# Attention scan beside two dense layers on one core: reversed heads, merged K and scores in 32-column diagonal blocks

## The chip, the core and the metric

The kernel runs on one core of a Trainium2 chip. The metric is the device time of one execution in microseconds (us), and lower is better. The core has TensorE (PE; its weight loads are listed as PEld), VectorE (DVE), ScalarE (ACT), GpSimd (POOL) and SyncE (SP), each with its own instruction stream, which it works through strictly in order. They meet through semaphores.

## What is computed

Cut to what matters, the reference is a gated linear recurrence for every batch and head, and then two dense layers over all tokens:

```
a_n = a * min(|a|, 0.999) / (|a| + 1e-6)          # complex, one per token and channel
S_t = a_n[t] * S_{t-1} + k_t v_t^T                # 48x48 complex state, 768 tokens
y_t = q_t . real(S_t)
x = y as (3072 tokens, 384)
x = (silu(x @ w_gate) * (x @ w_val)) @ w_out      # 384 -> 1536 -> 384
out = max(x @ w1, x @ w2, x @ w3) @ w_out2        # 384 -> 768 -> 384
```

There are 4 batches, 8 heads and 768 tokens, all in float32.

## The kernel before, in words

**Slots.** The attention runs in 16 slots. A slot is one quad (4 heads) of one unit (384 tokens, three chunks of 128). Phases and magnitudes of the complex factors are kept apart. The phases turn q and k beforehand; the magnitudes are left to be applied between tokens, which is a triangular product. Real and imaginary parts lie below each other in 96 partitions, so QT, KT and MT (the turned q and k and the magnitudes) are 96 x 1536 tiles: four heads by 384 tokens.

**Levels.** The scores of a 128-token chunk are built in eight levels by blocks of doubling length h. `update` (L768, on DVE) multiplies the left halves of the blocks of K and the right halves of Q by products of magnitudes; PE then multiplies K by the right halves of Q (L493, a 128-column stationary tile and 64 moving columns; L484 is the level that needs only four 32 x 32 pieces); `drain` (L787, on DVE) copies the parts of sc that belong to the level into AT under a mask (L798, L807). The four heads are two halves (hd) of two heads each, so that a slot has 16 steps S0 to S15 (level c, half hd).

**What else is in a slot.** T0 to T8 transpose turned k, magnitudes and turned q through PE (L467), and ACT copies them out (L659). K transposes the levelled K back (L503, L663), U updates the 96 x 48 states (L514), Y makes the outputs (L529, L531). For the next slot the phases are prepared in the same time: a0 and a1 on ACT (squares; logarithm, exponential and square with two table loads, L630 to L634), d0 to d6 on DVE, of which d3 (L830) gives the inverse length; then POOL normalises and multiplies twelve tokens in a chain of eleven links (L293, L294, L299 to L304); PE transposes the result ("bp", L442); POOL scans 32 blocks (L317 to L330); PE transposes that ("pre", L451); DVE applies it (c0 to c2) and POOL turns k and q (L339). The loads of a wait for that turn.

**The dense layers as fill.** Tiles of 384 tokens of the dense layers are cut into 48 pieces f0 to f47 ("fills"), 25 for the first slot of a pair, the even slot, and 23 for the second, the odd one. f0 to f23 are gate and value pieces of three matmuls each (L411): ACT takes the even ones (Silu, L584), DVE multiplies in the odd ones (L748). f24 to f26 have twelve matmuls (L418, ACT copies them, L589). f27 to f44 are the three inputs of the maximum (L425): ACT takes every third one from f27 (L598), DVE the two others (L760). f45 to f47 are the output (L432). Four PSUM banks (mo) take them in turn.

**The order.** `plan` (L85) gives each step and each fill a place in units of one fill, and each engine issues the list sorted by it. PE and ACT use the same list; on DVE the fills stand 1.15 units later (LAG). Steps that an engine has no part in drop out of its list. S steps are at 3.6 + 0.9 i, a1 at 3.2, d2 at 5.2, d3 at 6.2, bp at 11.4, pre at 17.2, K at 19.6. The first two slots have no fills and an order of their own (`early_slot`); in the last slot there are no phases to prepare, and after it one tile of the dense layers runs alone.

So around the change PE's order in an even slot is "T6 T7 T8 f3 S0 S1 f4 S2 f5 S3 f6 S4 f7 S5 f8 S6 f9 S7 f10 S8 bp f11 S9 f12 S10 S11 f13 S12 f14 S13 f15 S14 f16 S15 pre f17 f18 f19 K0 K1 K2 f20 U".

Of the kernel before, what the change touches and what calls it, by code (L numbers as in the profile page):

```python
# [23 lines left out]
U32 = mybir.dt.uint32  # L24
# [4 lines left out]
P = 128  # L29
# [20 lines left out]
LEVELS = 8  # L50
HALF = CH // 2
# [16 lines left out]
SC_SLOT = 9  # L68
# [5 lines left out]
N_DVE, N_DVE_PHASE, N_TURN, N_CHAIN = (14, 13), 9, 39, 24  # L74
# [10 lines left out]
def plan(moe, lag=0.0):  # L85
# [6 lines left out]
    att += [(3.6 + 0.9 * i, ("S", i)) for i in range(2 * LEVELS)]  # L92
# [12 lines left out]
def early_slot(p):  # L105
# [5 lines left out]
    att += [(9.5 + 1.7 * i, ("S", i)) for i in range(2 * LEVELS)]  # L111
# [13 lines left out]
def program(nc, q, k, v, a_re, a_im, wg, wv, wo, w1, w2, w3, wo2, out):  # L125
    ctx = ExitStack()
    with ctx:
        def sb(name, shape):
            return ctx.enter_context(nc.sbuf_tensor(name, shape, FP32))
# [22 lines left out]
        QT, KT, MT = sb("QT", [E2, HS]), sb("KT", [E2, HS]), sb("MT", [E2, HS])  # L152
        MB = sb("MB", [E2, HS])
# [3 lines left out]
        AT = sb("AT", [P, HP, NC, CH])  # L157
        KN = sb("KN", [P, 3, 4, E2])
# [12 lines left out]
        masks = sb("masks", [P, LEVELS, HALF])  # L171
# [16 lines left out]
        leveled, states = sem("leveled"), sem("states")  # L188
# [157 lines left out]
        def _(sp):  # L346
# [44 lines left out]
            with sp.Fori(0, B - 1) as b:  # L391
                for p in range(EARLY, EARLY + SLOTS):
                    load_a(b, p + 1)
                    load_kq(b, p + 1)
                    load_v(b, p)
            load_a(B - 1, EARLY + 1)
            load_kq(B - 1, EARLY + 1)
            load_v(B - 1, EARLY)
            load_v(B - 1, EARLY + 1)
# [3 lines left out]
        def _(pe):  # L403
# [32 lines left out]
            def step(b, p, a):  # L436
# [32 lines left out]
                elif a[0] == "S":  # L469
                    c, hd = divmod(a[1], HP)  # L470
                    if c == 0 and hd == 0:
# [4 lines left out]
                    wait(pe, sc_drained[hd], sc_value(b, p, c) - 1)  # L476
                    for n in range(NC):
                        lo = hd * GS + n * CH
                        if c == LEVELS - 2:

                            h = 2 ** (c - 1)
                            for m in range(2):
                                r = 2 * h * m
                                last = nc.tensor.matmul(sc[r:r + h, hd, n * HALF + m * h:n * HALF + (m + 1) * h],  # L484
                                                        KT[:, lo + r:lo + r + h], QT[:, lo + r + h:lo + r + 2 * h],
                                                        start=True, stop=True)
                            continue
                        if c < 2:
                            rhs = QT[:, lo:lo + CH].rearrange("e (n two) -> e n two", two=2)[:, :, c]
                        else:  # L490
                            rhs = level_view(QT[:, lo:lo + CH], 2 ** (c - 1))[:, :, 1, :]
                        m = scored(c)
                        last = nc.tensor.matmul(sc[0:m, hd, n * HALF:(n + 1) * HALF], KT[:, lo:lo + m], rhs,  # L493
                                                start=True, stop=True)
                    last.then_inc(sc_filled[hd], 1)
                elif a[0] == "K":
                    f = TR_K + a[1]
                    if a[1] == 0:
                        pe.wait_ge(leveled, per_slot(b, p, 2 * LEVELS, 2 * LEVELS))
                    wait(pe, tr_drained[f % 2], tr_value(b, p, f) - 1)  # L500
                    for i in range(4):
                        lo = (a[1] * 4 + i) * CH
                        last = nc.tensor.transpose(tr[f % 2][:, i * E2:(i + 1) * E2], KT[:, lo:lo + CH],  # L503
                                                   ident[0:E2, 0:E2])
                    last.then_inc(tr_filled[f % 2], 1)
                elif a == "U":
                    pe.wait_ge(ld_v, per_slot(b, p, 16 * HQ, 16 * HQ))
                    for f in (TR_K + 1, TR_K + 2):
                        pe.wait_ge(tr_drained[f % 2], tr_value(b, p, f))
                    for hd in range(HP):  # L510
                        wait(pe, sc_drained[hd], sc_value(b, p, LEVELS) - 1)
                        for n in range(NC):
                            g = hd * NC + n
                            last = nc.tensor.matmul(sc[0:E2, hd, n * D:(n + 1) * D], KN[:, g // 4, g % 4, :],  # L514
                                                    vc[:, hd, n, :], start=True, stop=True)
                        last.then_inc(sc_filled[hd], 1)
                elif a[0] == "Y":
                    hd = a[1]
                    f = TR_Y + hd
                    pe.wait_ge(states, per_slot(b, p, 1, 1))  # L520
                    wait(pe, tr_drained[f % 2], tr_value(b, p, f) - 1)
                    for n in range(NC):
                        lo = hd * GS + n * CH
                        dst = tr[f % 2][:, n * D:(n + 1) * D]
                        h, n3 = hd * HG + n // NU, n % NU

                        state = n3 - 1 if n3 else NU - 1
                        inter = n3 > 0 or unit_of(p) > 0
# [47 lines left out]
        def _(act):  # L576
# [35 lines left out]

            def step(b, p, a):
# [38 lines left out]
                elif a[0] == "T":  # L652
# [4 lines left out]
                    dst = (KT, MT, QT)[i // 3][:, :].rearrange("e (h n j) -> e h n j", h=HQ, j=J)  # L657
                    src = tr[i % 2][0:E2, :].rearrange("e (j n h) -> e h n j", j=4, h=HQ)
                    nc.scalar.copy(dst[:, :, :, (i % 3) * 4:(i % 3) * 4 + 4], src).then_inc(tr_drained[i % 2], 1)  # L659
                elif a[0] == "K":  # L660
                    f = TR_K + a[1]
                    act.wait_ge(tr_filled[f % 2], tr_value(b, p, f))
                    nc.scalar.copy(KN[:, a[1]].rearrange("s i e -> s (i e)"), tr[f % 2][:, 0:4 * E2]).then_inc(  # L663
# [52 lines left out]
        def _(dve):  # L716
# [51 lines left out]
            def update(b, p, c, hd):  # L768
# [293 lines left out]
```

## Time and profile before

| quantity | value |
|---|---|
| time, median of 3 runs | 1795.08 us (1794.04 to 1795.53) |
| the profiled execution's own time | 1792.56 us |
| its span, first to last instruction | 1790.7 us |
| mean granted clock of TensorE | 0.919 of full speed |
| PE busy | 1601.8 us (89%), 8328 matmul records |
| PEld busy | 1124.7 us (63%) |
| DVE busy | 864.6 us (48%) |
| POOL busy | 615.4 us (34%) |
| ACT busy | 409.7 us (23%) |

Every float32 matmul of the program leaves two matmul records and two weight loads in the trace, so counts there are twice those of the code. Matmuls are pipelined: what a group costs PE is read from start to start, not from the busy time of one. The rows are of one execution, in us from the start of its span. In the timeline a row has the start, the length from the first start to the last end of the merged instructions, the engine, line and operation, the tile written and the tiles read, the shape, and the count; in brackets stands how long the engine was idle just before, and what ended that.

### The profile page before, as it was taken

The numbers are of one execution on the slowest core, as the hardware profiler recorded it, in microseconds if no ns is written. First come the engines' busy times: TensorE is split into PE (matmuls) and PEld (weight loads), VectorE is DVE, ScalarE is ACT, GpSimd is POOL, SyncE is SP. The second block draws the span as 40 slices with busy tenths as digits, with TensorE's granted clock in tenths as the row PEclk, the third lists the DMA queues.
The fourth block names the chain that finished last, engine by engine and source line by source line (L and its number), as shares of the span: only waits on it lengthen the run. The fifth ranks groups of instructions, "written<-read, shape, count | busy, mean of one in ns | idle before, by whom it ended". The sixth has DMA issues, their size and how long they took to land.

```text
span 1790.7 us, 23552 instructions
## 1 busy us (share of the span) xinstructions
PE 1601.8 (89%) x8328; PEld 1124.7 (63%) x8328; DVE 864.6 (48%) x1532; ACT 409.7 (23%) x670; POOL 615.4 (34%) x981
## 2 busy tenths in 40 slices
PE   0688889999898989999899898989989898999999
PEld 0578666656566666666666566666666666666655
DVE  6778463654616464273645536265451736434001
ACT  2330411314122141212313050131413123110100
POOL 1413081452617254071723607154360816300000
PEclk9755689998999998998999988999899999999999
DMA  8000101010010100001010010101001010000000
GB/s 310 27 21 1 33 1 34 1 34 14 1 34 1 49 1 27 8 1 47 1 34 1 1 48 1 34 1 40 8 1 33 1 47 0 8 0 6 9 0 14
DMA packets 42735, 41.75 MB, mean 23 GB/s; under 512 B 27120, under 2 KB 32496, under 8 KB 42608
## 3 DMA queue, kind: packets, MB, share of 16 engines
q1 hardware_dynamic: 39152, 35.40, 6.4%
q10 hardware_dynamic: 3456, 4.72, 0.7%
q8 instruction: 72, 1.18, 0.3%
q14 instruction: 55, 0.45, 0.1%
HBM read 35.39 MB, written 4.72 MB: 22 GB/s over the span
## 4 chain that ended last, share of the span: by engine, by line
PE 37%; issue 28%; POOL 20%; DVE 9%; ACT 2%; DMA 2%; POOLq 1%; SPq 0%; DVEq 0%; ACTq 0%
PE mo L425 10%; PE mo L411 10%; PE sc L493 8%; POOL chain_tmp L299 6%; POOL un L304 4%; POOL un L303 4%; PE mo L418 3%; DMA un<-in_a_im_dram 2%; PE mo L432 2%; POOL q L339 2%; POOL un L293 1%; POOL un L294 1%; DVE QT L785 1%; POOL tmp L339 1%; DVE AT L807 1%
## 5 line engine op out<-in xcount | busy, mean ns | idle before, releaser
L493 PEld LDWEIGHTS sc<-QT,KT 96*128 96x128 f32 (+1 forms) x2688 | 339.1, 203 | 99.8 <-DVE KT L779 34.5
L493 PE MATMUL sc<-QT,KT 96*128 96x64 f32 (+1 forms) x2688 | 346.2, 286 | 24.9 <-DVE KT L779 17.7
L425 PE MATMUL mo<-x2T,w_sb 128*128 128x384 f32 x864 | 314.2, 507 | 0.7 <-ACT x2T L589 0.7
L293 POOL TENSOR_TENSOR un<-un,tmp 128x576 f32<-128x576 f32 x14 | 27.7, 1978 | 653.6 <-DVE tmp L830 653.6
L411 PE MATMUL mo<-xT,wg_sb 128*128 128x384 f32 x576 | 225.4, 531 | 5.1 <-ACT xT L681 3.9
L411 PE MATMUL mo<-xT,wv_sb 128*128 128x384 f32 x576 | 219.5, 520 | 0.0
L425 PEld LDWEIGHTS mo<-x2T,w_sb 128*128 128x128 f32 x864 | 160.3, 196 | 91.6 <-issue 8.6
L807 DVE COPY_PREDICATED AT<-masks,sc 128x384 f32<-128x384 uint32 x192 | 123.0, 641 | 145.8 <-PE sc L493 145.6
L418 PE MATMUL mo<-h,wo_sb 128*128 128x384 f32 x576 | 188.7, 487 | 0.0
L411 PEld LDWEIGHTS mo<-xT,wg_sb 128*128 128x128 f32 x576 | 112.2, 205 | 73.8 <-issue 19.4
L418 PEld LDWEIGHTS mo<-h,wo_sb 128*128 128x128 f32 x576 | 108.4, 190 | 72.6
L411 PEld LDWEIGHTS mo<-xT,wv_sb 128*128 128x128 f32 x576 | 110.2, 203 | 62.0 <-issue 9.1
L748 DVE TENSOR_TENSOR h<-h,mo 128x384 f32<-128x384 f32 x96 | 52.6, 548 | 197.3 <-PE mo L411 193.5
L584 ACT ACTIVATE h<-mo 128x384 f32<-128x384 f32 x96 | 46.9, 489 | 354.1 <-PE mo L411 354.1
L785 DVE TENSOR_TENSOR QT<-QT,MB 96x384 f32<-96x384 f32 x192 | 126.8, 660 | 0.0
L784 DVE TENSOR_TENSOR KT<-KT,MB 96x384 f32<-96x384 f32 x192 | 121.1, 631 | 9.7 <-DVE h L748 1.4
L900 DVE TENSOR_TENSOR MB<-MT 96x768 f32<-96x768 f32 x16 | 15.5, 970 | 221.8 <-ACT MT L659 221.8
L299 POOL TENSOR_TENSOR chain_tmp<-un 128x192 f32<-128x192 f32 x154 | 111.4, 724 | 12.1
L432 PE MATMUL mo<-wo_sb,h 128*128 128x384 f32 x288 | 96.5, 490 | 6.7 <-DVE h L760 6.7
L339 POOL TENSOR_TENSOR tmp<-kn,un 128x576 f32<-128x576 f32 x26 | 36.0, 1404 | 172.6 <-DVE un L863 172.6
L760 DVE TENSOR_TENSOR h<-h,mo 128x384 f32<-128x384 f32 x96 | 52.6, 548 | 79.1 <-PE mo L425 78.9
L304 POOL TENSOR_TENSOR un<-chain_tmp 128x48 f32<-128x48 f32 x154 | 87.4, 568 | 0.0
(126 smaller groups left out, 1852.6 us busy)
## 6 DMA issues: line engine op xcount, KB each, us to landing
kn<-in_k_dram SPq DMA_DIRECT2D x16, 288.0 KB, 4.2
qn<-in_q_dram SPq DMA_DIRECT2D x16, 288.0 KB, 4.2
vc<-in_v_dram SPq DMA_DIRECT2D x64, 72.0 KB, 2.2
out_dram<-o_sb ACTq DMA_DIRECT2D x24, 192.0 KB, 1.9
un<-in_a_re_dram SPq DMA_DIRECT2D x15, 288.0 KB, 3.2
un<-in_a_im_dram SPq DMA_DIRECT2D x15, 288.0 KB, 3.2
w_sb<-in_moe_w_dram SPq DMA_DIRECT2D x3, 1152.0 KB, 15.3
wg_sb<-in_moe_w_gate_dram SPq DMA_DIRECT2D x1, 2304.0 KB, 10.6
```

What stands on the lines that cost most here:

```text
L299: link(eng.tensor_tensor(t[:].rearrange("x (c e) d -> x c e d", c=2), un[:, :, j - 1:j, :].to_broadcast([P, 2, 2, D]), un[:, :, j, :].rear ...
L303: eng.tensor_tensor(un[:, 0, j, :], t[:, 0], t[:, 3], ALU.subtract)
L304: link(eng.tensor_tensor(un[:, 1, j, :], t[:, 1], t[:, 2], ALU.add))
L339: ins = eng.tensor_tensor(dst[:, :, c, :], src[:], un[:, c], ALU.mult)
L411: last = nc.tensor.matmul(mo[bank][:, 0:TOK], w[:, c, g * P:(g + 1) * P], xT[:, c, :], start=c == 0, stop=c == KM - 1)
L418: last = nc.tensor.matmul(mo[bank][:, 0:TOK], wo_sb[:, g, m * P:(m + 1) * P], h1[:, g, :], start=g == 0, stop=g == K1 - 1)
L425: last = nc.tensor.matmul(mo[bank][:, 0:TOK], w3_sb[i][:, c, g * P:(g + 1) * P], x2T[:, c, :], start=c == 0, stop=c == KM - 1)
L432: last = nc.tensor.matmul(mo[bank][:, 0:DM], h2[:, g, n * P:(n + 1) * P], wo2_sb[:, g, :], start=g == 0, stop=g == K2 - 1)
L493: last = nc.tensor.matmul(sc[0:m, hd, n * HALF:(n + 1) * HALF], KT[:, lo:lo + m], rhs, start=True, stop=True)
L784: nc.vector.tensor_tensor(Kl, Kl, right, ALU.mult)
L785: nc.vector.tensor_tensor(Qr, Qr, left, ALU.mult).then_inc(leveled, 1)
L807: nc.vector.copy_predicated(dst, mask, src).then_inc(sc_drained[hd], 1)
```

## The change

In words, part by part:

1. **Reversed heads.** Two of the four heads of a quad (face 1) are written into QT, KT and MT in reversed token order, by ACT: each T copy of 512 elements becomes two of 256, the second with negative steps. v of these heads is loaded in reversed order, and turned back where the state update needs it by one matmul with an anti-diagonal `flip` in each K step; QR is Q of these heads turned back (an ACT copy of 96 x 768) for the outputs.
2. **Merged K.** The left halves of K of face 0 and the right halves of face 1 are interleaved into one tile MK by an ACT copy of 96 x 768: two copies in S0 (after T8), one in each of S2 to S5. PE waits for them (mk_built).
3. **Diagonal blocks.** A slot has eight S steps over all four heads, at 3.8 + 1.85 i, instead of sixteen over two. S0 to S5 multiply 32 columns of MK by 32 columns of Q, four windows for each of six pairs of chunks, into 32 partitions each: 48 matmuls in S0, 24 in each of S1 to S5. S6 has 24 of 32 x 32 and S7 12 of 64 x 64.
4. **Drains.** DVE copies S0 to S5 with 8-bit masks into DB (128 x 384), 192 elements a partition at a time (two copies for S0). ACT spreads DB into AT with eight copies of 32 partitions in S7, and copies the results of S6 (four copies) and S7 (two) there itself.
5. **Updates.** On DVE one multiplication of K and one of Q over 96 x 768 replace two of each over 96 x 384; between S0 and S1 Q is multiplied by MT as a whole (96 x 1536).
6. KN shares the memory of MK; the loop of SP is unrolled; POOL builds the constants (flip, 8-bit masks, zeroed AT and DB) in another way.

The core of the diff:

```diff
-    att += [(3.6 + 0.9 * i, ("S", i)) for i in range(2 * LEVELS)]
+    att += [(3.8 + 1.85 * i, ("S", i)) for i in range(STEPS)]
...
# PE, step S
-                    if c > 0:
-                        pe.wait_ge(leveled, per_slot(b, p, 2 * LEVELS, 2 * (c - 1) + hd + 1))
+                        pe.wait_ge(mk_built, per_slot(b, p, N_MK, 2))
+                    else:
+                        if 2 <= step_n <= 5:
+                            pe.wait_ge(mk_built, per_slot(b, p, N_MK, step_n + 1))
+                        elif step_n > 5:
+                            pe.wait_ge(k_leveled, per_slot(b, p, N_LEVELS, step_n - 1))
+                        pe.wait_ge(q_leveled, per_slot(b, p, STEPS, step_n))
...
+                    for pr in range(PAIRS):
+                        if step_n == 0:
+                            for kind in range(2):
+                                for w in range(0, CH, WIN):
+                                    rhs = free(QT[:], pr * CH + w + kind, [[FW + 1 - 2 * kind, 2], [2, WIN // 2]])
+                                    dst = free(out, kind * FACES * HW + pr * WIN // 2, [[HW, 2], [1, WIN // 2]], w, WIN)
+                                    last = nc.tensor.matmul(dst, MK[:, kind, pr * CH + w:pr * CH + w + WIN], rhs,
+                                                            start=True, stop=True)
...
# PE, step K
+                    last = nc.tensor.matmul(tr[f % 2][:, 4 * E2:4 * E2 + 2 * D], flip[:],
+                                            vc[:, 1, a[1] * 2:a[1] * 2 + 2, :].rearrange("s n d -> s (n d)"),
+                                            start=True, stop=True)
...
# ACT
+                elif a[0] == "S" and a[1] <= 5:
+                    step_n = a[1]
+                    if step_n == 1:
+                        return
+                    if step_n == 0:
+                        for f in (1, 2):
+                            act.wait_ge(tr_drained[f % 2], tr_value(b, p, f))
+                        built = 1
+                    else:
+                        act.wait_ge(sc_filled[step_n % 2], sc_value(b, p, step_n // 2 - 1))
+                        act.wait_ge(k_leveled, per_slot(b, p, N_LEVELS, step_n - 1))
+                        built = step_n + 1
...
+                    ins = nc.scalar.copy(free(MK, (step_n - 1) % 2 * FW if step_n else 0, dims), src)
+                    ins.then_inc(mk_built, 1)
+                    if step_n == 0:
...
+                        nc.scalar.copy(free(MK, FW, [[2, FW // 2], [1, 2]]), src).then_inc(mk_built, 1)
+                elif a[0] == "S" and a[1] == 7:
+
+                    act.wait_ge(sc_drained[1], sc_value(b, p, 2))
+                    for w in range(0, CH, WIN):
+                        for face in range(FACES):
+                            src = free(DB[:], face * PAIRS * WIN, [[WIN, PAIRS], [1, WIN]], w, WIN)
+                            nc.scalar.copy(tokens(face, w, WIN, w, WIN), src)
+                    blocks(b, p, 6)
+                elif a == "end":
+                    blocks(b, p, 7)
+                    act.wait_ge(q_leveled, per_slot(b, p, STEPS, STEPS))
+                    nc.scalar.copy(free(QR[:], UT - 1, [[UT, HG], [-1, UT]]),
+                                   free(QT[:], FW, [[UT, HG], [1, UT]])).then_inc(qr_ready, 1)
...
# DVE
-            def update(b, p, c, hd):
+            def update(b, p, step_n):
...
+                nc.vector.tensor_tensor(k, k, k_by, ALU.mult).then_inc(k_leveled, 1)
+                dve.wait_ge(sc_filled[(step_n - 1) % 2], sc_value(b, p, (step_n - 1) // 2))
+                nc.vector.tensor_tensor(q, q, q_by, ALU.mult).then_inc(q_leveled, 1)
...
+                    elif step_n == 1:
+                        dve.wait_ge(sc_filled[0], sc_value(b, p, 0))
+                        nc.vector.tensor_tensor(QT[:], QT[:], MT[:], ALU.mult).then_inc(q_leveled, 1)
+                        drain(b, p, 0)
+                    else:
+                        update(b, p, step_n)
+                        if step_n <= 6:
+                            drain(b, p, step_n - 1)
```

What the lists say at the places that matter. First ACT in an even slot after T8, before the change: L659 is T8's copy, L630 to L634 are a1, L584 is fill f4.

```order
L659 COPY QT<-tr 96x128x4
L625 ISA
L630 ACT_TABLE_LOAD
L630 ACTIVATE tmp<-tmp 128x576
L631 ISA
L632 ACT_TABLE_LOAD
L632 ACTIVATE tmp<-tmp 128x576
L633 REGISTER_ALU
L634 ACTIVATE tmp<-tmp 128x576
L584 ACT_TABLE_LOAD
L584 ACTIVATE h<-mo 128x384
```

The same place after the change: L717 is T8's copy, L682 to L686 are a1, L734 and L738 the two copies that S0 waits for, L619 is f4.

```order
L717 COPY QT<-tr 96x2x32x4
L677 ISA
L682 ACT_TABLE_LOAD
L682 ACTIVATE tmp<-tmp 128x576
L683 ISA
L684 ACT_TABLE_LOAD
L684 ACTIVATE tmp<-tmp 128x576
L685 REGISTER_ALU
L686 ACTIVATE tmp<-tmp 128x576
L734 COPY MK<-KT 96x768
L738 COPY MK<-KT 96x768
L619 ACT_TABLE_LOAD
```

The two copies of MK have come in behind a1 and ahead of f4. Next ACT in the same slot after the change, right behind the fill f6; L734 are the copies of MK for S2, S3 and S4, L619 the fills f8 and f10.

```order
L728 ISA
L729 ISA
L734 COPY MK<-KT 96x768
L619 ACTIVATE h<-mo 128x384
L620 REGISTER_ALU
L729 REGISTER_ALU
L734 COPY MK<-KT 96x768
L619 ACTIVATE h<-mo 128x384
L620 REGISTER_ALU
L728 REGISTER_ALU
L729 REGISTER_ALU
L734 COPY MK<-KT 96x768
```

Each copy stands right behind the fill that PE works on just ahead of the step that waits for the copy. Last DVE in an even slot around d3, before: L826 and L828 are d2, L779 and L798 an update and a drain of K and scores, L830 is d3, which POOL waits for.

```order
L826 SCALAR_TENSOR_TENSOR tmp<-tmp 128x576
L730 REGISTER_ALU
L828 TENSOR_SCALAR tmp<-tmp 128x576
L730 REGISTER_ALU
L779 TENSOR_TENSOR KT<-KT,MT 96x384
L798 TENSOR_TENSOR AT<-sc,masks 128x384
L830 TENSOR_TENSOR tmp<-tmp 128x576
```

And after the change: L917 and L919 are d2, L995 is the multiplication of Q as a whole, L890 the two drains of S0, L921 is d3.

```order
L917 SCALAR_TENSOR_TENSOR tmp<-tmp 128x576
L822 REGISTER_ALU
L919 TENSOR_SCALAR tmp<-tmp 128x576
L822 REGISTER_ALU
L994 ISA
L995 TENSOR_TENSOR QT<-QT,MT 96x1536
L890 COPY_PREDICATED DB<-masks,sc 128x2x96 x2
L921 TENSOR_TENSOR tmp<-tmp 128x576
```

What stands between d2 and d3 has changed: it is now the work that needs the scores of S0.

## Rows read from the trace of the kernel before

**Rows 1.** Waits of PE: who, for whom, us in total, times, longest.
```profile
PE tr L442 <- POOLq L1010: 58.4, 13, 5.0
```

**Rows 2.** Timeline of all engines in an even slot, T8 to POOL's start.
```profile
1274.21 0.58 ACT L659 COPY QT<-tr 96x512 f32<-96x512 f32 x1 [0.24 <-PE tr L467]
1274.81 1.28 ACT L630 ACT_TABLE_LOAD   x1
1275.95 2.79 PE L493 MATMUL sc<-QT,KT 96*128 96x64 f32 x24
1278.82 0.68 ACT L634 ACTIVATE tmp<-tmp 128x576 f32<-128x576 f32 x1
1281.76 0.74 DVE L830 TENSOR_TENSOR tmp<-tmp 128x576 f32<-128x576 f32 x1
1282.59 1.98 POOL L293 TENSOR_TENSOR un<-un,tmp 128x576 f32<-128x576 f32 x1 [40.38 <-DVE tmp L830]
...
1288.53 0.95 DVE L782 TENSOR_TENSOR QT<-QT,MT 96x768 f32<-96x768 f32 x1
```

**Rows 3.** Timeline of PE: bp and U of that slot and of the next, odd one.
```profile
1308.07 0.59 PE L442 MATMUL tr<-ident,un 128*48 128x128 f32 x2 [4.74 <-POOLq L1010]
...
1339.30 2.16 PE L514 MATMUL sc<-vc,KN 128*96 128x48 f32 x24
...
1416.61 0.59 PE L442 MATMUL tr<-ident,un 128*48 128x128 f32 x2 [4.14 <-POOLq L1010]
...
1447.59 4.14 PE L432 MATMUL mo<-wo_sb,h 128*128 128x384 f32 x12 [0.99 <-DVE h L760]
1451.56 2.16 PE L514 MATMUL sc<-vc,KN 128*96 128x48 f32 x24
```

**Rows 4.** Timeline of POOL: links and ends of its chain in both slots.
```profile
1287.20 0.92 POOL L299 TENSOR_TENSOR chain_tmp<-un 128x192 f32<-128x192 f32 x1
...
1306.68 0.59 POOL L299 TENSOR_TENSOR chain_tmp<-un 128x192 f32<-128x192 f32 x1
...
1307.59 0.28 POOL L304 TENSOR_TENSOR un<-chain_tmp 128x48 f32<-128x48 f32 x1
...
1391.38 1.98 POOL L293 TENSOR_TENSOR un<-un,tmp 128x576 f32<-128x576 f32 x1 [47.80 <-DVE tmp L830]
...
1416.13 0.28 POOL L304 TENSOR_TENSOR un<-chain_tmp 128x48 f32<-128x48 f32 x1
```

**Rows 5.** Timeline of POOL: first and last of the chain in the first slot.
```profile
55.73 1.96 POOL L293 TENSOR_TENSOR h<-h,tmp 128x576 f32<-128x576 f32 x1 [45.92 <-DVE tmp L830]
...
77.63 0.28 POOL L304 TENSOR_TENSOR h<-chain_tmp 128x48 f32<-128x48 f32 x1
```

**Rows 6.** Windows of 1 us, PE: length, busy (records), granted clock, DMA share, GB/s.
```profile
1306.00:1307.00 1.00, 0.00 (x0) 0.60 0.00 0
...
1313.00:1314.00 1.00, 1.00 (x11) 0.98 0.00 0
```

**Rows 7.** Chain that ended last: start, length, what; scores and fills without a wait.
```profile
1593.22 2.63 PE sc L493 x24
...
1667.74 48.50 PE mo L411 x144
```

**Rows 8.** Timeline of PE in the last slot: narrow score steps, each followed by a fill.
```profile
1628.60 0.57 PE L484 MATMUL sc<-QT,KT 96*32 96x32 f32 x24
1629.10 2.20 PE L425 MATMUL mo<-x2T,w_sb 128*128 128x384 f32 x6
...
1633.87 0.91 PE L493 MATMUL sc<-QT,KT 96*64 96x64 f32 x12
1634.71 2.20 PE L425 MATMUL mo<-x2T,w_sb 128*128 128x384 f32 x6
```

**Rows 9.** Groups by line and shape: count, busy us, mean ns of one, idle before.
```profile
L663 ACT COPY KN<-tr 128x384 f32<-128x384 f32 x48 | 21.6, 481 | 47.6 <-PE tr L503 47.6
...
L925 DVE TENSOR_TENSOR ST<-ST_tmp,sc 96x192 f32<-96x192 f32 x32 | 11.2, 350 | 1.1
```

More of the change, by code:

```diff
@@ L390, in _ @@
                     load_v(0, p)
[L391 to L399, printed above, removed]
+            for p in range(EARLY, B * SLOTS):
+                if p + 1 < B * SLOTS:
+                    load_a(0, p + 1)
+                    load_kq(0, p + 1)
+                load_v(0, p)
         @block.tensor
@@ L476, in step @@
[L476 to L489, printed above, removed]
-                        else:
[L491 to L494, printed above, removed]
@@ L505, in step @@
                     last.then_inc(tr_filled[f % 2], 1)
                 elif a == "U":
-                    pe.wait_ge(ld_v, per_slot(b, p, 16 * HQ, 16 * HQ))
                     for f in (TR_K + 1, TR_K + 2):
                         pe.wait_ge(tr_drained[f % 2], tr_value(b, p, f))
[L510 to L516, printed above, removed]
+                    for face in range(FACES):
+                        wait(pe, sc_drained[face], sc_value(b, p, STEPS // 2) - 1)
+                        for n in range(PAIRS):
+                            g = face * PAIRS + n
+                            last = nc.tensor.matmul(sc[0:E2, face, n * D:(n + 1) * D],
+                                                    KN[:, g // 4, g % 4 * E2:g % 4 * E2 + E2], value_rows(face, n),
+                                                    start=True, stop=True)
+                        last.then_inc(sc_filled[face], 1)
@@ L926, in step @@
+                        link(b, p, nc.vector.tensor_tensor(grouped, before, decay(n), ALU.mult))
+                        after = ST[:, q, n].rearrange("e (f h) d -> e f h d", f=FACES)
+                        link(b, p, nc.vector.tensor_tensor(after, grouped, upd(n), ALU.add))
                     nc.vector.sem_inc(states, 1)
@@ new lines, in _ @@
+            seq(nc.gpsimd.affine_select(out=flip[:], in_=flip[:], compare_op=ALU.not_equal, fill=1.0, base=1 - P,
+                                        pattern=[[1, P]], channel_multiplier=1))
+            seq(nc.gpsimd.memset(AT[:], 0.0))
+            seq(nc.gpsimd.memset(DB[:], 0.0))
+            seq(nc.gpsimd.tensor_tensor(same[:, 0:WIN], ident[:, 0:WIN], ident[:, WIN:2 * WIN], ALU.add))
+            for w in (2, 3):
+                seq(nc.gpsimd.tensor_tensor(same[:, 0:WIN], same[:, 0:WIN], ident[:, w * WIN:(w + 1) * WIN], ALU.add))
@@ new lines, in _ @@
+            for kind in range(2):
+                for face in range(FACES):
+                    src = free(same[:], kind ^ face, [[0, PAIRS], [2, WIN // 2]])
+                    seq(nc.gpsimd.tensor_copy(free(masks[:, kind], face * HW, [[WIN // 2, PAIRS], [1, WIN // 2]]), src))
+            h, at = 1, 0
+            while h < WIN:
+                blocks = WIN // (2 * h)
+                for face in range(FACES):
+                    src = free(same[:], at + face, [[0, PAIRS], [2, blocks], [0, h]])
+                    dst = free(masks[:, level_step(h) + 1], face * HW, [[WIN // 2, PAIRS], [h, blocks], [1, h]])
+                    ins = nc.gpsimd.tensor_copy(dst, src)
+                    if 2 * h < WIN or face == 0:
+                        seq(ins)
+                after = at + WIN // h
+                if 2 * h < WIN:
+                    pairs = free(same[:], at, [[2, blocks], [1, 2]])
+                    seq(nc.gpsimd.tensor_tensor(same[:, after:after + blocks], pairs[:, :, 0], pairs[:, :, 1], ALU.add))
+                h, at = 2 * h, after
```

262 lines of the change are left out of this document (152 added, 110 removed).

## The prediction

> **What bounds the kernel now.** I read the waits of PE first, then the timeline of one even slot on all engines and of the odd slot behind it, then windows of 1 us around PE's longest idle time, and last durations by line. PE is busy 89% of the span, yet in 13 of the 14 slots with fills it stands still at "bp" until POOL has finished its chain: 58.4 us in all [rows 1], 4.74 and 4.14 us in the two slots that I follow [rows 3]. The clock goes with it. In the even slot PE's last matmul before bp ended at 1308.07 - 4.74 = 1303.3; the granted clock fell to 1.2 GHz between 1306 and 1307 and was back at 2.4 GHz at 1313 [rows 6], 4.9 us after PE had resumed, which costs another 2.4 us. So up to bp a slot is set by when POOL starts and how long it takes; from bp to the end PE's own work sets it.
>
> When POOL starts is a chain too [rows 2]. T8's copy on ACT ends at 1274.79; a1 keeps ACT until 1279.50 (4.7 us, half of it table loads); DVE's d2 and d3 follow; POOL starts at 1282.59, 7.8 us after T8's copy. Meanwhile PE went on with S0 at 1275.95: before the change S0 needs nothing from a1. The chain took POOL 25.3 us (to 1307.87) here and 25.0 in the odd slot [rows 2, 4].
>
> **Durations used.** ACT copies: 512 elements 0.58, 384 elements 0.48 [rows 2, 9], so 0.0008 per element: 256 cost 0.375, 768 cost 0.8. DVE: 768 elements 0.95, 192 elements 0.35 [rows 2, 9], so 1536 cost 1.75 and a fill's 384 about 0.55. The 8-bit masks and the new strides are shown nowhere; the same element counts stand for them, at the worst twice that (the 768-element copy of ACT 1.6). PE: 24 records of the old scores 2.63, a fill 48.50 / 24 = 2.02 [rows 7]; 24 records of 32 x 32 delay the next fill by 0.50, 12 of 64 x 64 by 0.84 [rows 8].
>
> **PE's work.** Scores before: 12 half steps at 1.31, two at 0.50, two at 0.84: 18.5 us a slot. After: S0 has 96 records, 4 x 0.50 = 2.0; S1 to S6 have 48, 1.0 each; S7 24 of the wide kind, 1.7: 9.7 us. The three flips (six records, at most 0.11 each) add 0.7. That is 8.1 us less per slot, 130 us in 16 slots, if PE were free to use it. The Trainium skill, "TensorE: Matmul & The Clock Gate", section "Wait — 56ns, not 53.3ns?", speaks against the 0.50: it says that matmuls never start closer than about 25 ns however narrow they are. The row has 24 in 0.50 us, 21 ns at most, so the trace disagrees a little; by the rule S0 would take 2.4 and the others 1.2, some 10 us more in all.
>
> **What it gets instead, even slot up to bp.** ACT now has the two copies for S0 behind a1, as its list shows, and PE waits for both:
> - T copies are split, 2 x 0.375 instead of 0.58; over the three that alternate with PE, +0.5: T8's copy ends at 1275.3.
> - a1 4.7, two copies 1.6: S0 can start at 1281.6. PE has been idle since f3's end (about 1276.4), 5.2 us, longer than the wait that lowered the clock before.
> - S0 therefore runs at 1.2 GHz: between 2.0 and 4.0, I take 3.0: 1284.6.
> - Queued on DVE behind the wait for S0 are the whole Q (1.75), two drains (0.7) and only then d3 (0.74); with four hand-overs of 0.1, POOL starts at 1288.2, 5.6 us later than before.
> - POOL's chain: not shorter than with its quiet links (the last one 1306.68 to 1307.87, 1.19; eleven of them and the 4.6 until the first [rows 2, 4] are 17.7), not longer than 25.3, since DVE works less beside it. In the first slot it took 22.2 [rows 5]. I take 23.5, between that and 25: bp at 1288.2 + 23.5 + 0.2 = 1311.9, 3.8 late.
> - PE arrives before that: 1284.6 + seven fills 14.1 + S1 to S4 4.0 + 1.0 for the rest of the slow clock + waits. In the even slot f6, f8 and f10, just ahead of S2, S3, S4, are ACT's, and the copy of K stands behind each: 0.2 + 0.5 for the fill, 0.8 + 0.1 for the copy, 1.6 three times, and about 0.5 more at S2 (a2's table loads) and at S3 (d5, d6): 5.8. So 1309.5, and a wait of 2.4 at bp; whatever PE saves up to there only lengthens it. The clock held for more than 2 us of the wait before [rows 6], so I take it as not falling here.
>
> **From bp to U, even slot.** 31.2 us before (1308.07 to 1339.30) [rows 3]. Less S9 to S15, 3 x 1.31 + 1.0 + 1.7 = 6.6; less 2.4, as the clock no longer falls; plus S5, S6, S7 3.7, flips 0.7, and new waits: S5 1.6 (ACT's f12 ahead), S6 and S7 0.7 each (DVE takes a fill, then K and Q: 0.2 + 0.55 + 1.9 + 0.1 against the 2.0 of the fill that covers it), K2 1.2 (on ACT the two copies of S7 and QR stand ahead of the copies out of K): 4.2. Sum -0.4. The eight spreads (8 x 0.33) and four copies of S6 on ACT lie beside f17 and f18; they delay c0 by 3 us, which costs nothing as long as k and q are turned before the next T0 and the load of a keeps its distance to U. Even slot: 3.8 - 0.4 = **+3.4**.
>
> **Odd slot.** d3 also stands behind the maximum of f29, which PE does after S0: it ends 3.0 after S0 (2.0 and 1.0 for the slow clock) and takes DVE 0.75, 1.3 more than Q and the drains, and it cost part of that before too: shift 6.0, bp at 1391.38 + 6.0 + 23.5 + 0.2 = 1421.1 against 1416.61, 4.5 late. Fewer fills there are ACT's, so PE arrives at about 1416.6 and waits 4.5, with the clock falling as before. From bp: -6.6 + 3.7 + 0.7, waits 1.9 (S6, S7, K), less the wait of 0.99 ahead of the output fill [rows 3]: -1.3. Odd slot: **+3.2**.
>
> **Sum.** Seven even and six odd slots: 7 x 3.4 + 6 x 3.2 = 43. The last slot prepares no phases, so no a1 stands ahead: -8.1 + 5.3 of waits = -2.8. The first two slots lose DVE work but have ACT in their chain: 0, within 3 each. POOL's constants: fewer but longer operations, 0, within 3. In all +40 on the profiled execution's 1792.6: 1832.6; the median of the runs is 2.5 above that execution, so **1835 us**.
>
> **Rivals.**
> - *POOL speeds up (faster).* DVE loses a third of its score work, and POOL's links are 1.19 beside a quiet DVE, on average 1.9 in the even slot's chain (20.7 over 11). With a chain of 20 us PE's own arrival sets bp: even +1.4 - 0.4, odd +1.0 - 1.3 - 2.4 (the clock stays up): 7 - 16 - 3 = -12, 1783. It decides from about 21.5 us downwards, where the odd slots lose their slow clock. For it: the quiet links; against: 22.2 in the first slot, with DVE only partly busy. "SBUF — State Buffer", section "SBUF: two separate sides", in the Trainium skill has GpSimd blocked for the whole of a DVE operation with two SBUF inputs, and that is this rival's mechanism; the trace's two kinds of link agree. The new updates have two such inputs as well, and are longer each. Chance 0.13.
> - *The clock stays low (slower still).* If the new waits of about 2 us before S2, S3 and S4, or the narrow matmuls themselves, keep PE at 1.2 GHz up to bp, PE arrives 4 to 5 us later than I say and the fills behind bp start slow in even slots too: +2 to +4 a slot, 1860 to 1885. For it: half a clock already follows each wait at bp; against: in the wait at bp it held for more than 2 us first [rows 6]. Copies that cost ACT or DVE double belong here, since they come at the same place. Chance 0.20.
> - *The waits at S0 are real, but the rest is better than I reckon:* S5 to S7 without waits (-3 a slot) or a chain of 22: 1795 to 1815. Chance 0.12.
> - My own account, 1815 to 1855: 0.55.
>
> A measurement here tells 0.2% (3.6 us) from no change. Below 1791.5: 0.14; within: 0.06; above: 0.80. The range leaves out most of the first rival and the end of the second: 1797 to 1872.
>
> **What would show it.** Right: PE idle about 5 us before S0 in 13 slots, released by ACT's copy of MK, with the granted clock at half behind it; POOL's start 12 to 14 us after T8's copy; waits of 1 to 2 us before S2 to S5 in even slots, also for ACT; PE still waiting for POOL at bp; DVE clearly less busy, ACT some 12 us a slot busier. Wrong: no wait at S0, a chain on POOL of 20 us, or bp earlier in the slot than before. The forecast fails on the sign if PE's time from bp to U drops by more than 4 us.

## The result

The changed kernel takes 1804.14 us (median of five runs, 1801.7 to 1810.69) against 1795.08 us (five runs too, 1794.04 to 1795.53): 1.0057 times as long, 95% interval 1.0035 to 1.008. It is slower, as forecast, but by 9 us and not by 40. The profiled execution took 1801.7 us, its span is 1799.9 us (before: 1790.7), the mean granted clock 0.896 (0.919).

PE's busy time fell from 1601.8 to 1406.1 us and DVE's from 864.6 to 736.2; ACT's rose from 409.7 to 597.7, 11.8 us a slot. PE's waits after the change, columns as in [rows 1], which has the longest row of before:

```profile
PE sc L513 <- ACT MK L734: 95.8, 38, 4.0
PE sc L506 <- ACT MK L738: 81.5, 16, 5.8
PE sc L513 <- DVE QT L875: 32.5, 18, 2.8
...
PE tr L457 <- POOLq L1122: 28.2, 12, 4.7
PE sc L519 <- DVE QT L875: 27.1, 24, 1.7
```

L506 is S0, L513 are S1 to S5, L519 S6 and S7. S0 waits in all 16 slots, the later steps for ACT's copies of merged K or for DVE's update of Q, and the wait at bp (L457) has halved. The even slot that [rows 2, 3] follow, from T8's copy to U, in the timeline of all engines after the change:

```profile
1280.82 0.64 ACT L717 COPY QT<-tr 96x256 f32<-96x256 f32 x2 [0.18 <-PE tr L482]
1281.47 1.28 ACT L682 ACT_TABLE_LOAD   x1
...
1286.06 1.16 ACT L734 COPY MK<-KT 96x768 f32<-96x768 f32 x1
1287.12 1.17 ACT L738 COPY MK<-KT 96x768 f32<-96x768 f32 x1
1288.42 1.51 PE L506 MATMUL sc<-QT,MK 96*32 96x32 f32 x96 [5.70 <-ACT MK L738]
1289.86 3.43 PE L426 MATMUL mo<-xT,wg_sb 128*128 128x384 f32 x6
1289.99 1.75 DVE L995 TENSOR_TENSOR QT<-QT,MT 96x1536 f32<-96x1536 f32 x1 [2.54 <-PE sc L506]
...
1293.33 1.97 POOL L311 TENSOR_TENSOR un<-un,tmp 128x576 f32<-128x576 f32 x1 [44.72 <-DVE tmp L921]
...
1317.45 0.38 PE L457 MATMUL tr<-ident,un 128*48 128x128 f32 x2 [0.50 <-POOLq L1122]
...
1348.09 1.14 PE L542 MATMUL sc<-vc,MK 128*96 128x48 f32 x12
```

The table loads and a1 stand between T8's copy and the two copies of merged K; PE idles 5.70 us for these; DVE gets the whole Q only then, and POOL starts 11.9 us after T8's copy (7.8 before). Counted from the slot's first T, POOL starts 4.5 us later than before, and in the odd slot behind it 5.9 us later. The granted clock goes down in S0's wait (windows of 1 us, columns as in [rows 6]):

```profile
1280.00:1281.00 1.00, 0.86 (x6) 1.00 0.00 0
1286.00:1287.00 1.00, 0.00 (x0) 0.50 0.00 0
1288.00:1289.00 1.00, 0.58 (x44) 0.50 0.00 0
...
1291.00:1292.00 1.00, 1.00 (x3) 0.50 0.00 0
```

So the waits up to bp are the ones forecast, though not all of their size. By stages, from the starts of PE's instructions in all 16 slots of both timelines (us, after less before, summed over the slots of a kind; slots are counted from 0, the one followed is slot 12):

| stage | forecast | measured |
|---|---|---|
| up to the first T | 0 | +1.4 |
| first two slots | 0 | -9.5 (-4.7, -4.8) |
| first T to bp, seven even slots | 7 x 3.8 = +26.6 | +20.5 (+1.9 to +4.6) |
| first T to bp, six odd slots | 6 x 4.5 = +27.0 | +36.1 (+5.7 to +6.3) |
| bp to U, seven even slots | 7 x -0.4 = -2.8 | -10.0 (-0.3 to -2.7) |
| bp to U, six odd slots | 6 x -1.3 = -7.8 | -23.1 (-3.5 to -4.6) |
| U to the next T, all of them | 0 | -0.2 |
| last slot and the end | -2.8 | -5.9 |
| sum | +40 | +9 (span: +9.2) |

### The profile page after: what moved, and what is told of

Read it like the earlier page. It is cut to its first block, busy times and chain, and to the rows that moved or that the text cites. A ratio compares the mean times of both kernels' runs of the same rounds, so it can differ in the third digit from the quotient of the medians.

```text
span 1799.9 us, 29752 instructions
## 1 busy us (share of the span) xinstructions
PE 1406.1 (78%) x11496; PEld 904.6 (50%) x11496; DVE 736.2 (41%) x1148; ACT 597.7 (33%) x1150; POOL 626.0 (35%) x989
## 4 chain that ended last, share of the span: by engine, by line
issue 31%; PE 30%; POOL 19%; DVE 10%; ACT 6%; DMA 2%; POOLq 1%; SPq 0%; DVEq 0%; ACTq 0%
PE mo L426 10%; PE mo L440 7%; POOL chain_tmp L317 6%; PE mo L447 3%; POOL un L321 3%; POOL un L322 3%; PE mo L433 3%; DVE QT L875 2%; DMA un<-in_a_im_dram 2%; POOL q L357 1%; POOL un L311 1%; PE sc L542 1%; PE sc L519 1%; DVE un L951 1%; DVE KT L873 1%
## 5 line engine op out<-in xcount | busy, mean ns | idle before, releaser
L440 PE MATMUL mo<-x2T,w_sb 128*128 128x384 f32 x864 | 334.5, 543 | 0.7 <-ACT x2T L624 0.7
L440 PEld LDWEIGHTS mo<-x2T,w_sb 128*128 128x128 f32 x864 | 177.6, 213 | 119.4 <-issue 37.2
L426 PEld LDWEIGHTS mo<-xT,wg_sb 128*128 128x128 f32 x576 | 120.3, 215 | 89.8 <-issue 31.5
L513 PE MATMUL sc<-QT,MK 96*32 96x32 f32 x3840 | 54.2, 208 | 135.1 <-ACT MK L734 95.8
L619 ACT ACTIVATE h<-mo 128x384 f32<-128x384 f32 x96 | 47.0, 490 | 311.9 <-PE mo L426 311.8
L513 PEld LDWEIGHTS sc<-QT,MK 96*32 96x32 f32 x3840 | 45.4, 120 | 178.1 <-issue 78.0
L317 POOL TENSOR_TENSOR chain_tmp<-un 128x192 f32<-128x192 f32 x154 | 120.6, 783 | 12.1
L875 DVE TENSOR_TENSOR QT<-QT,MB 96x768 f32<-96x768 f32 x96 | 107.5, 1120 | 0.0
L873 DVE TENSOR_TENSOR KT<-KT,MB 96x768 f32<-96x768 f32 x96 | 98.1, 1022 | 15.4 <-PE sc L519 5.5
L734 ACT COPY MK<-KT 96x768 f32<-96x768 f32 x80 | 73.2, 915 | 84.8 <-DVE KT L873 78.5
L633 ACT COPY h<-mo 128x384 f32<-128x384 f32 x48 | 23.0, 479 | 213.8 <-PE mo L440 213.8
L506 PE MATMUL sc<-QT,MK 96*32 96x32 f32 x1536 | 23.2, 236 | 81.5 <-ACT MK L738 81.5
```

The source lines that it names most:

```text
L317: link(eng.tensor_tensor(t[:].rearrange("x (c e) d -> x c e d", c=2), un[:, :, j - 1:j, :].to_broadcast([P, 2, 2, D]), un[:, :, j, :].rear ...
L426: last = nc.tensor.matmul(mo[bank][:, 0:TOK], w[:, c, g * P:(g + 1) * P], xT[:, c, :], start=c == 0, stop=c == KM - 1)
L440: last = nc.tensor.matmul(mo[bank][:, 0:TOK], w3_sb[i][:, c, g * P:(g + 1) * P], x2T[:, c, :], start=c == 0, stop=c == KM - 1)
L513: last = nc.tensor.matmul(dst, lhs, rhs, start=True, stop=True)
L734: ins = nc.scalar.copy(free(MK, (step_n - 1) % 2 * FW if step_n else 0, dims), src)
L873: nc.vector.tensor_tensor(k, k, k_by, ALU.mult).then_inc(k_leveled, 1)
```

## Experiments

My theory after the result: the waits are as forecast, and what failed are the prices of what goes with them. Its rivals: the waits at S0 to S4 are cover for POOL and cost nothing, or TensorE's saving simply counts in full. Ratios are to the kernel before, with 95% intervals.

**What a narrow step costs (e2, e9).** e2 has each matmul of S1 to S5 twice, e9 the same matmuls in another order:

```
 e2   +  for _ in range(2): last = nc.tensor.matmul(dst, lhs, rhs, ...)
 e9   -  for pr in range(PAIRS): for w in range(0, CH, WIN): ...
      +  for w in range(0, CH, WIN): for pr in range(PAIRS): ...
```

> The changed kernel with each of the 48 narrow matmuls of S1 to S5 issued twice (same result): 240 more in a slot. Theory A (the first two slots run at 1.2 GHz and TensorE-bound there in the kernel before, so the narrow matmuls taken away gave 4.6 us in each; in the other slots part of TensorE's work is cover behind its waits): about +4 us in each of the first two slots, and in the others 1 to 2 of the 2.8 us that 5 x 0.56 us come to: about 1804 + 8 + 14 x 1.5 = 1833 us. Rival B (TensorE sets every slot): 14 x 2.8 + 8 = +47, 1851 us. Rival C (all of it hidden, first two slots set by VectorE): within 1800 to 1808 us.

> The changed kernel with the 24 narrow matmuls of S1 to S5 in another order: all six of one 32-row stretch of the output one after the other, instead of going round the four stretches. The forecast priced such a step at 1.0 us (0.50 us for each 24 records); it took 0.56 us for 48. Theory A (matmuls into different 32-row stretches run side by side, and a step costs what its fullest stretch costs: 12 records in the kernel before, on two stretches, 12 in the changed one, on four): in the new order a step takes about 48 x 42 ns = 2.0 us, 1.5 us more for each of five steps; by what e2 showed (2.8 us of such work cost 23 us) the kernel comes to 1850 to 1880 us. Rival B (a record costs 12 ns in any order, 48 of them 0.56 us): 1800 to 1808 us.

e2: 1827.14 us, ratio 1.0186 (1.0173 to 1.02). e9: 1833.74 us, 1.0221 (1.0205 to 1.0236). PE's timeline at S1 of slot 12, first the changed kernel, then e9 (where L506 is the line of S1 to S5):

```profile
1295.16 0.63 PE L513 MATMUL sc<-QT,MK 96*32 96x32 f32 x48
1295.72 2.20 PE L426 MATMUL mo<-xT,wg_sb 128*128 128x384 f32 x6
```

```profile
1314.40 1.41 PE L506 MATMUL sc<-QT,MK 96*32 96x32 f32 x48
1315.74 2.20 PE L426 MATMUL mo<-xT,wg_sb 128*128 128x384 f32 x6
```

From start to start 48 records take 0.56 us when the four 32-row stretches of the output take turns, and 1.34 us when each stretch takes its twelve records in a row. So e9's rival B, 12 ns a record in any order, is out; its theory A holds in kind, though its 2.0 us a step and its 1850 us were too much. In e2 rivals B (TensorE sets every slot) and C (all of it hidden) are out. In both runs the even slots pay (e2 about 3 us, e9 4 to 7 us; the last of them less), the odd ones hardly (e2 0.1 to 0.8; e9 1 to 2 us less): there PE waits for POOL at bp in the changed kernel, 1.6 to 4.7 us, and in e9 0.8 us at most. The first two slots changed by 0.3 us at most, against e2's expected +4.

**What sets the first two slots (e5, e12).** e5 adds VectorE work ahead of each drain, e12 leaves out half the score matmuls of the second slot of the kernel before:

```
 e5   +  for i in range(2): tensor_tensor(scratch, wide, wide, ALU.mult)   # in drain()
 e12  -  for n in range(NC):
      +  for n in range(0, NC, 2 if is_early(b, p) and p == 1 else 1):
```

> The changed kernel with two extra VectorE products (128x384, about 0.55 us each, into a spare buffer) ahead of each of the six drains of S0 to S5: about 6.6 us more of VectorE's time in a slot. e2 showed that TensorE's narrow matmuls don't set the first two slots. Theory A (VectorE's updates, drains and scan set those two slots, so the change gained there by taking VectorE instructions away): +5 to +6 us in each of the two; in the others d3, behind the drain of S0, starts GpSimd's chain 1.1 us later and the rest is hidden, +1 us each: 1804 + 12 + 13 = 1829 us. Rival B (the loop over ScalarE's copies sets the two slots, VectorE has slack): 0 to +2 us in each of them, 1817 us.

> The kernel before, with every second score matmul of its second slot left out (the scores of half the blocks of that slot are not computed). This slot was 4.8 us shorter in the changed kernel, all of it between bp and U. Theory A (VectorE sets it, as e2 and e5 say): the slot stays within 1 us of 79.3 us. Rival B (TensorE at 1.2 GHz, busy for 24 of the 27 us from bp to pre, set it in the kernel before, and VectorE only afterwards): bp to pre 4 us or more shorter.

e5: 1845.96 us, 1.0287 (1.0273 to 1.03). The products took 0.70 us each, 8.4 us a slot and not 6.6; the first two slots are 4.6 and 4.2 us longer, about half of that, the others 1.3 to 4.3, more than the 1 us expected. e12: 1789.48 us in one run; its second slot is 3.9 us shorter. Windows from bp to pre of that slot (length; busy us of PE, PEld, DVE, ACT, POOL; granted clock) of the kernel before, of the changed one and of e12:

```profile
151.22:178.17 26.95, 24.22 (x160) 22.79 (x160) 23.78 (x61) 0.36 (x1) 0.00 (x0) 0.50 0.01 2
```

```profile
147.81:169.17 21.36, 5.54 (x219) 4.48 (x219) 17.37 (x42) 6.51 (x16) 0.00 (x0) 0.50 0.01 2
```

```profile
150.74:174.59 23.85, 13.83 (x81) 11.86 (x81) 22.20 (x60) 0.36 (x1) 0.00 (x0) 0.50 0.00 1
```

PE, at 1.2 GHz there (granted clock 0.50), and DVE were both nearly full before. Taking PE's half away gave 3.1 us of this window and left DVE at 22.2 of 23.9; the change takes from both, and the window falls to 21.4, in which only DVE is still busy most of the time. So e12's theory A (within 1 us) is out, and rival B comes a little short of its 4 us: PE set the slot, DVE stood just behind it, and the change relieved both.

**What the waits up to bp cost (e1, e7, e4, e6).**

```
 e1   +  POOL, at the head of slot(): wait for T1, T2's drains; 2 x tensor_copy(MK, KT)
      -  ACT, step S0: the same two copies (they stay there in the first two slots)
 e7   -  (6.2, "d3")      +  (5.3, "d3")           # S1 is at 5.65
 e4   +  DVE, step n: K update of n+1, then (wait for the scores) Q update of n, drain
 e6   +  DVE, step n: (wait for the scores) Q update of n, K update of n+1, drain
      +  ACT: the copies for S2 to S5 at 6.2, 8.35, 10.2, 12.05 (7.5, 9.35, 11.2, 13.05)
```

> The changed kernel, but the two copies of merged K for S0 are made by GpSimd (idle there) as soon as the K tiles are drained, in the 14 slots with fills. Theory A (S0's wait behind a1 is what lengthens a slot, and it reaches bp because d3, which starts GpSimd's chain, stands behind S1 on VectorE): S0 starts about 5.5 us earlier in each slot, GpSimd's chain starts about 2.5 us earlier, bp comes 2.5 us earlier, 13 x 2.5 = 33 us: about 1771 us. Rival B (bp is set by the waits at S2 to S4 and by GpSimd's chain, S0's wait is cover): S0 earlier, bp unmoved, 1800 to 1806 us. Rival C (GpSimd's copies hold VectorE up at the shared memory port): 1806 us or more.

> The changed kernel with d3 (which releases GpSimd's chain) ahead of S1's Q update and drain in VectorE's order; S0's wait stays. Theory A (d3 stands behind S0 through S1): GpSimd's chain starts 4 to 5 us earlier, TensorE's wait at bp (0.5 and 1.6 us) goes, and then TensorE's own waits set bp: -0.5 in even and -1.6 in odd slots, 1804 - 14 = 1790 us (1785 to 1800). Rival B (GpSimd's chain alone sets bp and what follows): 4 us less in each of 13 slots, 1752 us.

> The changed kernel, with VectorE's K update of each of the steps 2 to 6 issued one step earlier, ahead of the wait for the scores of the step before, so that ScalarE's copy of merged K for S2 to S5 can start earlier. Theory A (TensorE's waits at S2 to S5, 1.8 to 3.2 us each, are for these copies, but GpSimd's chain sets bp, as TensorE still waits 0.5 to 1.6 us for it there): the waits at S2 to S5 fall below 1 us each, the one at bp grows by as much, bp unmoved; behind bp the one at S5 (1.8 us) is gained: 1804 - 7 x 1.8 = 1791 us. Rival B (TensorE's own path sets bp): 13 x 5 us less, 1740 us. Rival C (VectorE then stalls on ScalarE's copies and d3 comes later): 1810 us or more.

> The changed kernel with ScalarE's copies of merged K for S2 to S5 one fill earlier in its order, and VectorE's K update right behind the Q update of the step before (e4 put it ahead of that, and the Q update then waited for ScalarE). Theory A (GpSimd's chain sets bp): the waits at S2 to S4 go (7 us in an even slot), the wait at bp grows by as much, bp 0.5 us earlier in even and 1.6 in odd slots, S5's wait (1.8) gained in even slots, and a lower clock behind the longer wait at bp takes 1 to 2 us back: 1795 us (1785 to 1810). Rival B (TensorE's own waits set bp): 5 us less in each of 13 slots, 1740 us. Rival C (ScalarE's copies ahead of the fills' Silu hold the fills up): above 1810 us.

e1: 1755.36 us, 0.979 (0.9777 to 0.9803), 49 us less than the changed kernel and 40 less than before. S0 starts 5.1 to 6.2 us earlier, POOL 1.9 to 4.0, bp 2.2 to 4.9: rival B, that this wait is cover, is out. ACT also has two copies less in e1, but that is not where the gain lies: PE's waits for ACT's copies at S1 to S5 grew from 95.8 to 115.6 us. The copies on POOL and its start in an even slot of e1:

```profile
1242.56 2.31 POOL L1110 COPY MK<-KT 96x768 f32<-96x768 f32 x2 [25.45 <-ACT KT L717]
1257.77 1.97 POOL L311 TENSOR_TENSOR un<-un,tmp 128x576 f32<-128x576 f32 x1 [12.90 <-DVE tmp L921]
```

e7: 1793.68 us, 0.9998 (0.9989 to 1.0007), 10 us less than the changed kernel where 14 were expected. POOL starts 4 to 7 us earlier, but PE then sets bp: in the even slots it moved by -3.0 to +2.0, and in the odd ones, where it came 3.4 to 6.2 earlier, bp to U grew by 2 to 3. With S0's wait in place POOL's start alone is worth little.

e4: 1880.27 us, 1.0461 (1.0435 to 1.0488), my worst guess; rival C came true: the K update, put ahead of the Q update, waits for ACT's copy of the same step and holds up the Q update that PE waits for. DVE's waits in e4, a row that the changed kernel doesn't have:

```profile
DVE KT L874 <- ACT MK L734: 137.2, 49, 4.2
```

e6: 1780.89 us, 0.9928 (0.9915 to 0.994): with the order mended and the copies ahead, 23 us less than the changed kernel. The wait for ACT's copies at S1 to S5 goes (that for DVE's Q there grows from 32.5 to 55.5 us), POOL's at bp grows from 28.2 to 92.1 us in all, and bp moves by -1.8 to +1.2: theory A, POOL's chain sets bp, better than expected by 14 us, as U comes earlier behind bp and the last slot gains.

**The wait at bp itself (e3).** In the kernel before, bp two fills and two score steps later (one step more than the expectation says):

```
      -  (11.4, "bp")     +  (12.65, "bp")
```

> The kernel before, with the bp transposes placed two fills and one score step later on TensorE. Theory A (the 4.7 us wait at bp lowers TensorE's granted clock behind it, and that makes bp to U 2 to 3.5 us longer; the changed kernel lost this wait): the wait at bp goes, the granted clock behind bp stays near 1.0, U comes 2 us earlier in a slot, pre becomes a wait for GpSimd: about 1795 - 13 x 2 = 1769 us. Rival B (GpSimd's scan behind bp sets U, so that bp 0.6 us later makes all later): 1795 + 8 = 1803 us.

e3: 1771.3 us, 0.987 (0.9856 to 0.9885). The wait at bp is gone, the granted clock from S0 to bp is 1.00 (0.97 to 1.00 before), bp is 0.8 to 2.3 us later, U 0.5 to 4.3 us earlier in the even slots and 0.9 to 1.7 in the odd, counted from the slot's first T. PE now waits 57.6 us at pre for POOL's scan, and the clock behind bp is 0.88 to 0.94, not the 1.0 that theory A asked for: the gain is fills moved ahead of bp, and the low clock moved to the wait at pre.

**All together (e8, e10, e11).** e8 is e1, e6 and e7 in one; e10 adds S1's Q update ahead of d2 (at 5.1) and bp at 12.6; e11 adds pre and c0 to c2 one fill later.

> The changed kernel with GpSimd's copies of merged K for S0 (e1), d3 ahead of S1 (e7) and the copies for S2 to S5 ahead (e6). Theory A (all three waits in series set bp, each gives only if the others go too): GpSimd's chain starts 4 us earlier than in e1, bp 4 us earlier, U the same or earlier: 1755 - 13 x 3 = 1716 us. Rival B (after e1 GpSimd's chain from d2, which waits for a1, sets bp and the rest is cover): 1745 to 1755 us.

> e8, with S1's whole-Q update ahead of d2 on VectorE (TensorE waited 4 us for it) and the bp transposes two fills later on TensorE (it waited 4 us there for GpSimd). Theory A (TensorE's idle time at S1 and bp is filled with fills that then don't stand behind bp, while GpSimd's chain sets bp): bp within 2 us of e8's, U 2 to 4 us earlier in a slot: 1734 - 13 x 3 = 1695 us. Rival B (d2 and d3, now behind the Q update, start GpSimd's chain up to 2.7 us later, and that chain sets the slot): 1734 to 1760 us.

> e10, with pre and c0 to c2 one fill later as well. Theory A (after e10 TensorE waits for GpSimd's scan at pre): 1 to 2 us less a slot than e10, 1680 us. Rival B (c2 later starts the turning of k and q later, and T0 waits for it): 10 us or more above e10.

e8: 1733.78 us, 0.9655 (0.9643 to 0.9668), between theory A's 1716 and rival B's 1745. e10: 1718.84 us, 0.9581 (0.9562 to 0.9599): bp 0.3 to 1.8 us earlier, but PE's waits at pre grew from 10 to 50 us in all, so only 15 of the 39 us expected. e11: 1668.94 us, 0.9295 (0.9277 to 0.9313), 126 us less than the kernel before: bp to U is 2.7 to 4.8 us shorter in every slot, and the next T comes no later behind U for it (0.3 us at most). PE's waits in e11:

```profile
PE sc L517 <- DVE QT L881: 73.3, 31, 3.9
PE tr L461 <- POOLq L1147: 52.4, 15, 4.2
...
PE tr L470 <- POOL bp L352: 19.6, 12, 3.1
```

## Why the direction was right and the size wrong

**Right: S0 waits behind a1.** Forecast 5.2 us, measured 5.70. POOL's start in the slot: 5.6 later forecast for the even slot, measured 4.5; 6.0 for the odd one, measured 5.9. The waits at S2 to S4 were 7.3 us in the even slot for my 5.8. e1 shows that S0's wait is what costs the time: without it 48 of the 56.5 us up to bp go. That these 56.5 are so near to the forecast's 53.6 is luck: the even slots came out 6.1 us below it and the odd ones 9.1 above. In the even slots POOL's start moved less than I said (3.3 to 4.6 us), and PE and POOL reach bp together (waits of 0 to 0.6 us for my 2.4). In the odd ones POOL's chain, which I had put at 23.5 us, is as long as before (24.8 to 25.4 for 25.0).

**Wrong: PE's work.** The step that failed is "S0 has 96 records, 4 x 0.50 = 2.0; S1 to S6 have 48, 1.0 each; S7 24 of the wide kind, 1.7: 9.7 us". Measured from start to start: S0 1.44, and that at 1.2 GHz, where I had 3.0; S1 to S6 0.56; S7 0.92 with its end: 5.7 us. I took 0.50 us for 24 records from [rows 8] and scaled by the count. But those 24 lie on two stretches of the output, twelve on each, and the 48 on four, twelve on each again: as long as the stretches take turns, the time goes with the fullest one. The wide kind says the same: 12 records on one stretch cost 0.84 [rows 8], 24 on two cost 0.84 as well (S7 in e9, 1358.86 to 1359.70). This is a rule that fits the steps here, and how the engine does it stays open: in e9 one stretch takes a record every 28 ns, at which twelve would be done in 0.34 us.

In the forecast's sum the price stands behind bp ("S5, S6, S7 3.7", measured 2.0: 1.7 us in each of 13 slots, 22 us) and in the last slot. These are the stages that came out better than forecast, by 22.5 and 3.1 us. e9 puts the total of the forecast back, 5.7 + 5 x 0.78 = 9.6 us, though on S1 to S5 alone, and costs 30 us more than the changed kernel; in the last slot, which prepares no phases, 3.9 us more of scores cost 3.85. That e9 as a whole takes 1834 us for the forecast's 1835 is chance: against the kernel before, its even slots pay 45.1 us (forecast 23.8), its odd ones 4.3 (19.2), and its first two slots are 9.4 us shorter (0).

The rule that I weighed there pointed the wrong way. The Trainium skill, "TensorE: Matmul & The Clock Gate", section "Wait — 56ns, not 53.3ns?", has matmuls never closer than about 25 ns; e9's twelve in a row, at 28 ns, agree with it, the changed kernel's, at 12 ns, don't, and the measurement decides. The same page of the Trainium skill, "Part 3: Packing small matmuls — row/col tiling", says that small matmuls on different parts of the array overlap, and that is what the two orders show.

**Where it showed: from bp to U.** The forecast had -10.6 us over all slots, and -33.1 came. This stage was full of PE work before, at a lowered clock; windows from bp to U of slots 10 to 13 (columns as above), before and after:

```profile
1095.60:1128.90 33.30, 33.04 (x184) 21.79 (x185) 18.23 (x32) 3.90 (x9) 15.70 (x29) 0.86 0.00 1
1207.14:1241.03 33.89, 32.65 (x191) 20.92 (x192) 19.79 (x33) 3.38 (x8) 19.14 (x32) 0.95 0.00 1
1308.07:1339.30 31.23, 30.99 (x185) 20.32 (x186) 18.53 (x32) 3.91 (x9) 16.57 (x30) 0.92 0.00 1
1416.61:1451.56 34.95, 33.70 (x190) 21.75 (x191) 19.04 (x33) 3.38 (x8) 19.12 (x32) 0.92 0.01 1
```

```profile
1102.14:1132.80 30.66, 24.75 (x209) 15.00 (x203) 16.10 (x21) 10.40 (x25) 18.79 (x30) 1.00 0.01 1
1217.12:1247.45 30.33, 28.30 (x209) 17.11 (x210) 13.48 (x19) 9.93 (x24) 19.78 (x32) 0.94 0.00 1
1317.45:1348.09 30.64, 24.75 (x203) 15.00 (x203) 16.14 (x21) 10.41 (x25) 18.66 (x30) 1.00 0.00 1
1431.14:1462.63 31.49, 28.11 (x209) 16.94 (x210) 14.90 (x21) 9.98 (x24) 20.64 (x32) 0.95 0.01 1
```

After the change all four take 30 to 31.5 us. The odd slot 11, second row, has about the same clock before and after (0.95, 0.94), so its -3.6 us are work: PE's busy time fell by 4.4 us and its idle time grew by 0.8. The forecast had -2.2 of work (-6.6 + 3.7 + 0.7) and 0.9 of waits; with S5 to S7 at their measured 2.0 us it would have been -3.0 in all. So the price of the narrow steps is most of the miss there. PE waits at bp much as forecast in five of the six odd slots (3.4 to 4.7 us for my 4.5), and only in slot 13, the one that I had followed, less:

```profile
1217.12 0.47 PE L457 MATMUL tr<-ident,un 128*48 128x128 f32 x2 [3.45 <-POOLq L1122]
...
1431.14 0.38 PE L457 MATMUL tr<-ident,un 128*48 128x128 f32 x2 [1.58 <-POOLq L1122]
```

The even slot that I had followed, the third row, fits (-0.6, forecast -0.4), but by luck: PE's busy time fell by 6.2 us where I had 4.6, and its idle time grew by 5.7 where I had 4.2. Every second even slot had the clock at 0.86 behind bp and took 33.3 us (-2.6), which one slot could not show. Nor does this lie in the kind of slot: e12 changed nothing behind the second slot of the kernel before, yet there slots 2 and 6 have a clock of 0.93 and take 30.9 us, and slots 5 and 9 have 0.83 and take 38.4 (35.0 before). Such differences of 2 to 3.5 us between slots are the clock's.

**Wrong: the first two slots.** "0, within 3 each": they gave 9.5 us. I had weighed ACT's copies and DVE's smaller load there, and had not looked at PE, busy 24.2 of 27 us at 1.2 GHz; e12 shows that PE's work there counted.

**The last slot:** -5.9 for -2.8; in e9, with the narrow steps at about the price of the forecast, it is -2.1.

**Rivals.** POOL's chain did not come to 20 us. The clock does stay low up to bp in the odd slots (0.75 to 0.87 from S0 to bp, 0.98 to 1.00 before), but bp, 6.0 late there for my 4.5, waits for POOL and not for PE. From bp to U the odd slots dropped by 3.5 to 4.6 us, about the 4 at which the forecast said its sign would fail, the even ones by 0.3 to 2.7. What came is nearest to the third rival, 1795 to 1815, though not for its reasons: S5 to S7 have waits of 1.8, 1.7 and 0.9 in the even slot, and the chain is not 22.

## What to carry to other kernels

Price a group of small matmuls by where its outputs lie, not by its count: look in the trace how many go to each stretch of rows, and in what order. Before forecasting a repeated slot, lay the starts of its stages side by side over all repeats: here two first slots bound by another engine and three even slots at a lower clock were worth 9.5 + 3 x 2.0, some 15 us. And where two engines reach the same point within a microsecond, forecast both. When a change frees an engine that waits, its order of work has to be drawn up anew: the same change was worth +9 us as it stood and -126 us once the copies, the chain's start and the waiting transposes had new places. Not all of that is the change's: moving bp alone gave the kernel before 24 us (e3), and how far it would come with the other moves was not tried.

## What the runs showed of the hardware

- 48 records of 32x32 matmuls: 0.56 us with the four stretches of output rows in turn, 1.34 us with each stretch's twelve in a row, at 2.4 GHz (granted clock 1.00); at 1.2 GHz and in turn 0.8 (S2 of slot 13, 1412.38 to 1413.18, granted clock 0.50). S0's 96 took 0.97 us in e1, where PE did not wait ahead of them.
- Two copies of 96x768 took POOL 2.31 us and ACT 2.23 us (1286.06 to 1288.29): POOL had stood idle for 25.45 us ahead of them.
- The wait of 5.70 us at S0 took the granted clock to 0.50; it was still 0.50 from 1291 to 1292, in the fill behind S0, which took 3.43 us where the same fill took 2.20 behind S1 (1295.72), at a clock of 1.00.
